# Sparse attention and two perceptron layers in one launch: three batches' attention interleaved with the first layer of the batches before them

### Which function is being tuned?

```python
scores = scale * np.matmul(q, k.transpose(0, 1, 3, 2))
thresh = np.max(scores, axis=-1, keepdims=True) - tau
scores = np.where(scores >= thresh, scores, -1000000000.0)
attn = np.exp(scores - np.max(scores, axis=-1, keepdims=True))
attn = attn / (np.sum(attn, axis=-1, keepdims=True) + 1e-09)
x = heads_side_by_side(np.matmul(attn, v))             # (2304, 512)

h = x @ moe_w_in                                       # layer 1
g = np.where(h >= 1, h, np.where(h <= -1, 0.0, (h + 1) ** 2 / 4))
x = g @ moe_w_out
h = x @ moe2_w_in                                      # layer 2
return (h - np.tanh(h)) @ moe2_w_out
```

### Which lines change?

The Python loops are unrolled, and every engine follows one list of steps. The first 42 tiles run alone. From step 43 on, a step holds one tile of attention and one slot of the layers: one hidden unit (12 matmuls into one of two hidden banks) and one projection unit (12 matmuls into one output bank). Three passes (layer 1 of batches 0, 1, 2; 32 units of each kind a pass, 34 slots) fall into steps 43 to 149; five passes follow. A projection unit sums only four chunks, and the quarters are added up in SBUF by VectorE. Weights are loaded and split by GpSimd in 512-column blocks for every pass (32 blocks a pass, four kept) instead of once a layer. Layer 1's results are written to DRAM and read back. Scores have two banks instead of four from tile 42 on; two of theirs become the hidden banks. The exponential is written into the tile that the mask then works on in place. The halves of a pair's output are moved across partitions by ScalarE and added by VectorE, no longer by a DMA and GpSimd. ScalarE makes the high half of g, and layer 1's activation takes one VectorE operation instead of two.

```diff
-            attention_steps(Run(pe, [
-                (TILE_LAG + 3, NTILE, turn_prob), (TURN_LAG, NTILE, turn_prep)] + [
-                (TILE_LAG + GROUP_STEP[g] + part, NTILE, group(g, ((0, 1), (2, 3, 4))[part]))
-                for g in range(4) for part in range(2)] + [
-                (SCORES_LAG, NTILE, scores), (0, NSTEP, first_hidden)]))
...
+    NA = 42
+    T0 = NA + 1
+    IN_ATT = 3 * SPP
+    PASS3 = 150
...
+    SCORES = [n if n < NA else n + 1 for n in range(NTILE)]
+    ROW_MAX = [n + 1 for n in range(NTILE)]
+    MASK = [n + 2 if n < NA - 1 else NA if n < NA else n + 1 for n in range(NTILE)]
+    TURN_P = [n + 3 for n in range(NTILE)]
+    PT_LOW = rising([n + 3 if n < NA - 3 else n + 4 for n in range(NTILE)])
+    GROUP = [TPP * u + (5, 9, 12, 13)[g] for u in range(NPAIR) for g in range(4)]
...
+    def slot_step(x):
+        if x < IN_ATT:
+            return T0 + x + x * (PASS3 - T0 - IN_ATT) // IN_ATT
+        return PASS3 + x - IN_ATT
...
-            ps_scores = ps(att, "ps_scores", [P, 4, 512])
-            ps_pt = ps(att, "ps_pt", [P, 2 * 512])
-            ps_o = ps(att, "ps_o", [P, 512])
-            ps_prep = ps(att, "ps_prep", [P, 512])
-        ps_h = ps(mlp, "ps_h", [P, 2, 512])
-        ps_y = ps(mlp, "ps_y", [P, KD, 512])
-        ps_out = ps(mlp, "ps_out", [P, 2, 512])
+        ps_scores = ps("ps_scores", [P, 2, 512])
+        ps_h = ps("ps_h", [P, 2, 512])
+        ps_pt = ps("ps_pt", [P, 2 * 512])
+        ps_o = ps("ps_o", [P, 512])
+        ps_y = ps("ps_y", [P, 512])
...
+            def load_block(n):
+                kind, unit, _ = blocks[n]
+                b, i = divmod(unit, UPP)
+                if n >= RS:
+                    sp.wait_ge(w_ready, n - RS + 1)
+                dst = w_raw[:, n % RS, :].rearrange("p (k c) -> p k c", k=QC)
+                if kind == "h":
+                    c = i // 2
+                    src = weights[b // B][0][:, c * P:(c + 1) * P].rearrange(
+                        "(k p) c -> p k c", p=P)
+                else:
+                    quarter, j = i // 8, i % 8 // 2
+                    src = weights[b // B][1][quarter * CW:(quarter + 1) * CW,
+                                             j * P:(j + 1) * P].rearrange("(k p) c -> p k c", p=P)
+                sp.dma_start(dst, src).then_inc(w_loaded[n % RS], 16)
+            def spill(b, j):
+                sp.wait_ge(y_added, adds(UPP * b + 25 + 2 * j))
+                sp.dma_start(x2[b, j], y_first[:, j, :]).then_inc(y_spilled[j], 16)
...
-            def swap_o(u, head):
-                wait_apart(sp, o_copied, 4 * u + 3 + head, sp_passed)
-                src, dst = ((64, 0), (0, 64))[head]
-                sp.dma_start(o_swap[dst:dst + 64, :], o_parts[src:src + 64, head, :]).then_inc(
-                    o_swapped[head], 16)
...
+            def split_x(piece):
+                b, kt = divmod(piece, KD)
+                if b < B:
+                    pool.wait_ge(x_added, 4 * piece + 4)
+                else:
+                    pool.wait_ge(x_loaded[piece % 2], 16 * ((piece - KD * B) // 2 + 1))
+                if b >= 2:
+                    pool.wait_ge(h_ready, UPP * (b - 1))
+                src = x_raw[:, piece % 2, :]
+                hi, lo = x_halves[:, b % 2, 0, kt, :], x_halves[:, b % 2, 1, kt, :]
+                nc.gpsimd.tensor_scalar(hi, src, 1.0, 1.0, ALU.mult, ALU.mult).then_inc(
+                    x_hi_done, 1)
+                pool.wait_ge(x_hi_done, piece + 1)
+                nc.gpsimd.tensor_tensor(lo, src, hi, ALU.subtract).then_inc(x_ready, 1)
+            def split_block(n):
+                pool.wait_ge(w_loaded[n % RS], 16 * (n // RS + 1))
+                if n >= WS:
+                    pool.wait_ge(*block_last(n - WS))
+                raw, hi, lo = w_raw[:, n % RS, :], w_half(0, n), w_half(1, n)
+                nc.gpsimd.tensor_scalar(hi, raw, 1.0, 1.0, ALU.mult, ALU.mult).then_inc(
+                    w_hi_done, 1)
+                pool.wait_ge(w_hi_done, n + 1)
+                nc.gpsimd.tensor_tensor(lo, raw, hi, ALU.subtract).then_inc(w_ready, 1)
...
+            def copy_group(u, g):
+                nth = 4 * u + g
+                act.wait_ge(o_ready, nth + 1)
+                if nth >= 2:
+                    act.wait_ge(x_added, nth - 1)
+                to = GROUP_HEAD[g] * D
+                nc.scalar.activation(o_half[to:to + D, nth % 2, 0:GROUP_N[g]],
+                                     ps_o[D - to:2 * D - to, 0:GROUP_N[g]],
+                                     ACT.Copy).then_inc(o_half_done, 1)
+            def first_curve(unit):
+                act.wait_ge(h_ready, unit + 1)
+                if unit >= 2:
+                    act.wait_ge(g_done, unit - 1)
+                h, o = ps_h[:, unit % 2, 0:TOK], curve[:, unit % 2, :]
+                if unit < B * UPP:
+                    nc.scalar.activation(o, h, ACT.Relu, bias=half_col[:, 0:1],
+                                         scale=0.5).then_inc(ramp_done, 1)
                 else:
+                    nc.scalar.activation(o, h, ACT.Tanh).then_inc(curve_done, 1)
+            def second_curve(unit):
+                if unit < B * UPP:
+                    act.wait_ge(ramp_done, unit + 1)
+                    o = curve[:, unit % 2, :]
+                    nc.scalar.activation(o, o, ACT.Square).then_inc(curve_done, 1)
+            def g_high(unit):
+                act.wait_ge(g_done, unit + 1)
+                if unit >= 16:
+                    act.wait_ge(p_ready, unit // 8 * 8 - 8)
+                nc.scalar.activation(g_slot(unit, 0), ps_h[:, unit % 2, 0:TOK],
+                                     ACT.Copy).then_inc(g_hi_done, 1)
...
+            for s in range(-10, NSTEP):
+                units = [x for x in range(NSLOT) if SLOT[x] == s]
+                for n in due(GROUP, s - 1):
+                    copy_group(*divmod(n, 4))
+                if s < NA:
+                    for n in due(TURN_P, s):
+                        pt_high(n, 0)
+                        pt_high(n, 1)
+                for n in due(ROW_MAX, s):
+                    exponent(n)
+                for x in units:
+                    if h_unit(x) is not None:
+                        first_curve(h_unit(x))
+                if s < NA:
+                    for n in due(TURN_QK, s):
+                        if n >= 8:
+                            stack(*divmod(n, 8))
+                for x in units:
+                    if h_unit(x) is not None:
+                        second_curve(h_unit(x))
+                for n in due(QK_HIGH, s):
+                    if n >= 4:
+                        qk_high(*divmod(n, 4))
+                for n in due(V_HIGH, s):
+                    v_high(*divmod(n, 2))
+                for x in units:
+                    if h_unit(x) is not None:
+                        g_high(h_unit(x))
+                for x in units:
+                    if p_unit(x) is not None:
+                        copy_y(p_unit(x))
+                if s >= NA:
+                    for n in due(TURN_QK, s):
+                        if n >= 8:
+                            stack(*divmod(n, 8))
+                    for n in due(TURN_P, s):
+                        pt_high(n, 0)
+                        pt_high(n, 1)
+                for n in due(OUT, s):
+                    copy_out(B + n // NOB, n % NOB)
...
+            def add_group(u, g):
+                nth, rows = 4 * u + g, slice(GROUP_HEAD[g] * D, GROUP_HEAD[g] * D + D)
+                dve.wait_ge(o_half_done, nth + 1)
+                if u >= 2:
+                    dve.wait_ge(x_ready, u - 1)
+                for col, row, n in group_columns(g):
+                    last = nc.vector.tensor_tensor(x_raw[rows, u % 2, row:row + n],
+                                                   ps_o[rows, col:col + n],
+                                                   o_half[rows, nth % 2, col:col + n], ALU.add)
+                last.then_inc(x_added, 1)
+            def g_full(unit):
+                dve.wait_ge(curve_done, unit + 1)
+                h, x = ps_h[:, unit % 2, 0:TOK], curve[:, unit % 2, :]
+                if unit < B * UPP:
+                    nc.vector.scalar_tensor_tensor(h, x, 1.0, h, ALU.min, ALU.max).then_inc(
+                        g_done, 1)
                 else:
+                    nc.vector.tensor_tensor(h, h, x, ALU.subtract).then_inc(g_done, 1)
+            def g_low(unit):
+                dve.wait_ge(g_hi_done, unit + 1)
+                nc.vector.tensor_tensor(g_slot(unit, 1), ps_h[:, unit % 2, 0:TOK],
+                                        g_slot(unit, 0), ALU.subtract).then_inc(g_ready, 1)
+            def add_y(unit):
+                if unit % UPP < 8:
+                    return
+                dve.wait_ge(p_ready, unit + 1)
+                dve.wait_ge(*y_taken(unit - 8))
+                nc.vector.tensor_tensor(y_part(unit), y_bank(unit)[:, 0:TOK], y_part(unit),
```

(148 more changed lines are left out.)

946 lines of the change are left out of this document (299 added, 647 removed).

### What does the profiler show before the change?

How to read it: one execution, slowest core, us unless ns; L and a number is a source line. 1 busy time by engine, 2 the same in 40 slices (tenths; PEclk the granted TensorE clock), 3 DMA queues, 4 the chain that set the end, 5 groups by cost and what they waited for, 6 DMA issues and landing times.

```text
span 1252.0 us, 25340 instructions
## 1 busy us (share of the span) xinstructions
PE 1171.4 (94%) x8624; PEld 1125.2 (90%) x8624; DVE 799.9 (64%) x1947; ACT 527.6 (42%) x1201; POOL 369.3 (30%) x431
## 2 busy tenths in 40 slices
PE   5898888888888899999999999799999999999998
PEld 5787777777778799999899999799999999999998
DVE  5999989999997855555455556874434343443432
ACT  5888878878874433333233333221211212112121
POOL 4776666666678700000000004960000000000000
PEclk9999999999999999999899999899999999999999
DMA  6524423424314300000000001320000000000000
GB/s 144 121 61 87 86 59 85 86 58 95 74 34 142 93 1 1 1 1 1 3 1 1 1 1 51 115 71 1 20 7 14 20 1 21 3 18 20 1 19 20
DMA packets 88740, 51.32 MB, mean 41 GB/s; under 512 B 59696, under 2 KB 76080, under 8 KB 88624
## 3 DMA queue, kind: packets, MB, share of 16 engines
q1 hardware_dynamic: 88624, 49.82, 16.5%
HBM read 30.93 MB, written 4.72 MB: 28 GB/s over the span
## 4 chain that ended last, share of the span: by engine, by line
PE 69%; DVE 19%; issue 8%; ACT 2%; POOL 1%; DMA 1%; SPq 0%; DVEq 0%; POOLq 0%; ACTq 0%
PE ps_y L1009 29%; PE ps_h L992 29%; DVE prob L803 7%; PE ps_pt L950 3%; PE ps_scores L937 3%; PE ps_o L969 2%; DVE g_lo L843 2%; DVE pt_second L793 2%; DVE g_hi L840 2%; DVE pt_first L793 1%; ACT mid L667 1%; DVE act_out L830 1%; PE ps_out L1021 1%; DVE mid L827 1%; DVE thresh L786 1%
## 5 line engine op out<-in xcount | busy, mean ns | idle before, releaser
L1009 PE MATMUL ps_y<-g_hi,w_late 128*128 128x288 f32 x1536 | 336.5, 296 | 11.1 <-DVE g_lo L843 11.0
L992 PE MATMUL ps_h<-x_halves,w_late 128*128 128x288 f32 x2304 | 338.9, 295 | 4.3 <-DVE mid L827 4.3
L992 PEld LDWEIGHTS ps_h<-x_halves,w_late 128*128 128x128 f32 x2304 | 317.6, 188 | 4.7 <-issue 4.7
L1009 PEld LDWEIGHTS ps_y<-g_hi,w_late 128*128 128x128 f32 x1536 | 256.5, 188 | 14.5 <-DVE g_lo L843 14.5
L1009 PE MATMUL ps_y<-g_lo,w_late 128*128 128x288 f32 x768 | 226.5, 295 | 0.0
L670 ACT ACTIVATE act_out<-ps_h 128x288 f32<-128x288 f32 x128 | 52.6, 411 | 318.3 <-PE ps_h L992 318.3
L840 DVE CAST g_hi<-act_out 128x288 fp32r<-128x288 f32 x256 | 99.3, 388 | 98.6 <-PE ps_y L1009 93.2
L834 DVE TENSOR_TENSOR act_out<-ps_h,act_out 128x288 f32<-128x288 f32 x128 | 58.5, 457 | 144.8 <-ACT act_out L670 144.8
L843 DVE TENSOR_TENSOR g_lo<-act_out,g_hi 128x288 fp32r<-128x288 f32 x256 | 139.6, 545 | 8.9
L1009 PEld LDWEIGHTS ps_y<-g_lo,w_late 128*128 128x128 f32 x768 | 144.7, 188 | 0.0
L937 PE MATMUL ps_scores<-k_stack,q_stack 128*128 128x288 f32 x640 | 120.4, 316 | 22.2 <-DVE prob L803 20.0
(11 more groups left out here) (73 smaller groups left out, 1822.3 us busy)
## 6 DMA issues: line engine op xcount, KB each, us to landing
k_stack<-k_stack SPq DMA_DIRECT2D x64, 144.0 KB, 2.4
w_raw<-in_moe_w_in_dram SPq DMA_DIRECT2D x24, 256.0 KB, 2.9
w_raw<-in_moe_w_out_dram SPq DMA_DIRECT2D x24, 256.0 KB, 3.1
o_swap<-o_parts SPq DMA_DIRECT2D x32, 144.0 KB, 2.4
out_dram<-out_rows_sb SPq DMA_DIRECT2D x24, 192.0 KB, 2.1
qk_raw<-in_q_dram SPq DMA_DIRECT2D x15, 288.0 KB, 3.8
qk_raw<-in_k_dram SPq DMA_DIRECT2D x15, 288.0 KB, 4.9
v_raw<-in_v_dram SPq DMA_DIRECT2D x32, 128.0 KB, 2.4
```

Of the source, the lines that this page charges most:

```text
L992: last = nc.tensor.matmul(ps_h[:, c % 2, 0:TOK], w_in_block(w, c, kt), x_halves[:, xslot, x, kt, :], start=kt == 0 and (w, x) == (0, 0), s ...
L1009: last = nc.tensor.matmul(ps_y[:, j, 0:TOK], w_out_block(w, c, j), (g_hi, g_lo)[g][:, c % 2, :], start=c == 0 and (w, g) == (0, 0), stop=c ...
```

### How long did it take before?

| What the page says | Before |
|---|---|
| profiled execution, span | 1252.0 us |
| TensorE matmul busy | 1171.4 us, 94% |
| TensorE weight load busy | 1125.2 us, 90% |
| VectorE busy | 799.9 us, 64% |
| ScalarE busy | 527.6 us, 42% |
| GpSimd busy | 369.3 us, 30% |
| DMA moved | 51.32 MB, mean 41 GB/s |
| ramp (Relu), square, one 128x288 | 499 and 537 ns |
| VectorE low half of g, one 128x288 | 545 ns |
| exponential, one 128x576 | 746 ns |

### What was expected?

The prediction took TensorE to bound the layers and VectorE's chain to pace the attention, leaving TensorE time to fill. 131 us alone, 540 interleaved, 525 for the other matmuls and 5 of output made 1201; predicted 1202 us, range 1170 to 1248.

### Did it help?

Slower: a run takes 4.0% more time than it did.

| | Before | After |
|---|---|---|
| median | 1253.17 us (1252.35 to 1258.71) | 1305.01 us (1301.45 to 1310.23) |
| ratio after to before | | 1.040 (95% interval 1.0372 to 1.0428) |
| profiled span | 1252.0 us | 1299.7 us |

The change made the kernel 4% slower. Two parts of the changed kernel's page: busy us with shares and instructions, and the granted TensorE clock in 40 slices of 32.5 us, in tenths of full speed.

What follows compares the result with a forecast made beforehand.

Steps and rivals of the forecast that it cites:

- The step that failed most: Tiles running alone: an estimated 15 us of start, then 43 steps at the old kernel's 2.7 us a tile, 131 us.
- the prediction's own load of 2.1 us: Attention: TensorE's work for one tile, 2.05 us, or 2.1 us with the ninth tile's extra products.
- The second step: Interleaved steps: 6% added to 508 us for in-order waits and first units waiting for x, giving 540 us.
- The load: 107 interleaved steps: 103 tiles at 2.1 us and about 2196 matmuls at 0.133 us, 508 us, 4.75 us a step.
- the single score buffer: Interleaved steps: it makes scores, maximum, exponential and mask a closed loop of about 3.5 us, a reason for the 6%.
- this wait the prediction had named: Interleaved stretch: the first units of batches 1 and 2 wait for their x; part of the 6%, no own size.
- The sign of a slower outcome that I had named: An interleaved step over 5.6 us because ScalarE's chain and VectorE's wait for each other; slower had chance 0.11.
- The last five passes: After the interleaved stretch: the other 3948 matmuls take 525 us and the last output 5 us.
- The weight streaming: Weight loads: 256 KB in 3 us for each 3.2 us of matmuls, hidden but with little room.
- the layers are bound by TensorE: Perceptron part: TensorE busy 188.66 of 190 us; the 6144 matmuls of both layers make 816 us, none taken away.
- the free time of TensorE in the attention: Old attention: about 0.6 us of a 2.7 us tile is free TensorE time, which the change fills for some 103 tiles.
- VectorE, ScalarE and GpSimd stay below the step: Interleaved steps: VectorE 2.4 plus some 1.4 us, GpSimd about 3.7, ScalarE's chain about 4, against 4.75 us a step.

Runs made afterwards that it cites:

- the fastest kernel: All orders of issue changed and the five steps without layer work put before the second and third pass, against the changed kernel: 1230.08 us, ratio to before 0.9797.

### Why was the prediction wrong?

It forecast 1202 us, 4% faster; the kernel takes 1305 us, 4% slower. The main cause of the measured outcome is the order in which each engine was given its work: with only orders of issue changed the same kernel took 1237.8 us. The larger part of the loss against the kernel before lies where nothing is interleaved. Up to the row maximum of the 43rd tile the changed kernel takes 177.5 us and the old one 120.0, 57 us more; from there to the end it takes 1122 us against 1132, 10 us less. Together that is the 48 us between the two profiled spans. Against the sum of the prediction (1201 us), 50 us are missing in the first stretch, 35 in the interleaved one and 13 in the last five passes.

**The step that failed most: "an estimated 15 us of start and 43 steps at 2.7 us, 131 us".** The price of a tile was taken from the old kernel, as if the change left the first 42 tiles alone. It rewrote them, and a tile there took 3.9 us (row maxima from 14.5 to 174.4 us for 41 tiles), against 2.5 us before. The price was itself read a little high: it took 111 tiles for a window of 300 us that runs past their end. The row maxima of the kernel before:

```profile
L779 DVE TENSOR_REDUCE neg_max<-ps_scores x144: 734/746/759, 13.8 to 379.3; 128x1 f32<-128x576 f32 x144
```

That is 2.56 us a tile and not 2.7, so TensorE had about 0.45 us of a tile free by the prediction's own load of 2.1 us, and not 0.6.

What was rewritten is this. The exponential is now written into one of the three tiles that the mask and the transposes use. In the steps for these tiles the transposes come one step after the mask where they came two steps after it, and the reciprocal was queued behind an older tile's low half, as it had been before the change. This closed a ring over four engines: transposes on TensorE, high half on ScalarE, low half and then the next tile's reciprocal on VectorE, normalisation on GpSimd, next transposes. The bank of the products with v is released by an addition on VectorE that stood last in its step, where a ScalarE copy had released it. With the reciprocal issued earlier the first hidden matmul came 11.3 us earlier, with the addition issued earlier 9.6 us, with both 31.2 us, and the kernel then took 1272.1 us. That these two waits cost what they gave back is shown; that it was the shorter lag which made the first one matter is read from the code, and the old lag was not tried. With both moved, about 26 us against the old kernel remain in this stretch (row maximum of the 43rd tile at 146.3 us, against 120.0). Two steps of about 4.5 us for every pair, at adjacent products with v, account for an estimated 15 of them (four pairs, 2 us more for each such step). The old kernel issued each of these products in two parts over two steps; what the change to one step costs was not measured by itself.

**The second step: 6% for waits in the interleaved steps.** The load was judged well, 508 us against 493.6 us by the spacing of the matmul starts. But the stretch took 575.3 us, 17% over the load. I named the single score buffer as the loop to fear; TensorE waited 1.0 us for it. The largest waits stood elsewhere: products with v right behind a turn of q or k, which had written into their bank, so that they waited for ScalarE's copy out of it (21.8 us idle), and the first hidden unit of a batch in the very step in which its x is split (16.3 us idle in three waits; this wait the prediction had named, without a size). With the turn issued before the projection, its copy and the addition moved up with it, the stretch fell by 19.0 us, with x split ahead of the normalisation by 6.6 us, and with all orders changed by 34.3 us, to 541.0 us. That last value is the 540 us of the sum, reached only after repair. The sign of a slower outcome that I had named, an interleaved step over 5.6 us, did not come: 107 steps in 575.3 us are 5.4 us each. The kernel was slower all the same, because the first stretch had been taken as safe.

**The last five passes** were put at 530 us and took 543.2. The load there is 528 us with the output's transposes, which the sum left out, another 10 us are lost between the matmuls, and 5 follow the last one. The weight streaming was judged right: TensorE shows no wait for a weight there.

**Right:** the layers are bound by TensorE, the free time of TensorE in the attention is there, and VectorE, ScalarE and GpSimd stay below the step. With nearly all interleaved weight splits cut to a sixteenth the kernel took 1303.6 us and the interleaved stretch 575.4 us, so GpSimd's weight splits cost nothing there. The GPSIMD Engine Reference of the Trainium skill (section 1, Specifications) says that GpSimd's SBUF interfaces are shared with VectorE, with contention for VectorE instructions in a 2-port mode or with two SBUF inputs. In this kernel 129 us less GpSimd work changed VectorE's busy time by 0.2 us, so no contention shows; but the large VectorE operations of this stretch read at least one operand from PSUM, so the case of two SBUF inputs is not tested.

**The clock.** In the first 181 us the mean granted clock was 0.85, that is near 54 us at the 1.2 GHz level. With the two orders changed it was 0.98 by itself. With filler matmuls instead it was 0.94, and the first hidden matmul came at 184 us, no earlier. In the fastest kernel, with these orders too, it was 0.95, and the first hidden matmul came at 148.0 us against 150.0 us at 0.98. So the low clock follows from the idle time and is not what holds this stretch; whether it adds a part to the rings is open, since the filler costs 22 us of TensorE's time itself. The Trainium skill (TensorE: Matmul & The Clock Gate, "What's actually happening") describes the lower rate as what an idle engine falls back to. The traces agree in the direction: TensorE was busy for 142 of 160 us in the old attention (180 to 340 us) at a clock of 1.00, and for 121 of 181 us in the new first stretch at 0.85. But no single wait between the 15th us and the first hidden unit was longer than 2.5 us, so many short waits did it here and not one long idle time.

The Trainium skill (Perfetto Trace Analysis, "Optimization Strategy") says that a kernel with regimes of different bottlenecks may be improved by interleaving them in addition to optimizing each one. Here the "in addition" decided: as written the interleaving was 4% slower; with only orders of issue and the place of five idle slots changed it took 1230.1 us, 0.980 of the old kernel (0.977 to 0.983).

### What carries over to other kernels?

When a change rewrites a stretch, price that stretch anew, even where it does "the same work": count the steps between each producer and its consumer, and for every buffer ask which engine frees it and what stands ahead of that in its queue. When two chains are merged on in-order engines, look for pairs in which a consumer stands right behind its producer, and put the other chain's work between them. Total busy time of the helper engines (here 70% and less) says nothing of such waits, and moving an instruction is cheap to try before the plan is given up.

### What was not expected of the hardware?

The granted clock fell to its lower level again and again while TensorE was busy in 121 of 181 us, with a mean of 0.85, and also during single waits of 6 us, behind which pairs of matmuls took 0.68 us instead of 0.43. And, a matter of the schedule, the cures of two waits that gave back 11.3 and 9.6 us alone gave back 31.2 us together.
